# First chunk of a recurrent attention kernel: near blocks in a tile of their own, state by ScalarE, block results by VectorE

## The chip, the core and the metric

The kernel runs on one core of a Trainium2 chip. Its time is the device time of one execution in microseconds (us). A core has TensorE (PE in the rows; PEld is its loading of weights), VectorE (DVE), ScalarE (ACT), GpSimd (POOL) and SyncE (SP), which here issues all transfers; each engine works through its own instructions in order and waits on semaphores for the others.

## What is computed

A linear recurrent attention with decay, then two expert layers. Everything is float32.

```python
# r, k, v, w: batch 4, heads 8, 768 steps, head_dim 48; u: heads x head_dim
for t in range(S):
    cur = einsum('bhd,bhe->bhde', u[None] * kt, vt)
    y[:, :, t] = einsum('bhd,bhde->bhe', rt, state + cur)
    state = wt[:, :, :, None] * state + einsum('bhd,bhe->bhde', kt, vt)
x = y as 3072 tokens x 384
x = (sigmoid(x @ w_gate) * (x @ w_val)) @ w_out      # 384 -> 1536 -> 384
g = maximum(x @ w_in, 0);  out = (g * g) @ w_out2    # 384 -> 2048 -> 384
```

## The kernel before

The 768 steps are cut into 6 chunks of 128 steps; a chunk is worked on for 4 groups of two heads, and such a piece is a unit, n = 4 * chunk + group. Chunk 0 has only attention; from chunk 1 on, the attention of chunk c runs slot by slot (12 slots a unit, written out in the code) between the products of the first expert layer for the tokens of chunk c - 1. After chunk 5 the rest of the experts follows.

In a unit, steps are first joined in blocks of 4: VectorE forms products of r, k, w inside the blocks (`work_in_blocks`: the steps called `rw`, `ww`, `rww`, `kw`, `total`, `rF1` to `rF3`, `kG2` to `kG0`, and `rk0` to `rk3` with their `sums`, which give weights `a_blk`). TensorE transposes `rf`, `kg` and `tb` to `rd`, `kd` and `total`. Then come five levels, 2 to 6, that double the distance each time: ScalarE keeps copies of `rd` and `kd` for the level (`set_aside`: `rz`, masked by head, and `ks`), VectorE multiplies `rd`, `total` and `kd` by the decay of the half next to them (`next_level`), and TensorE multiplies `rz` by `ks` (`pair_level`). What lies in the 32x32 diagonal blocks (levels 2, 3, 4) is near, levels 5 and 6 are far. ScalarE copies the far blocks from PSUM to `att` (`take_far`), VectorE the near ones (`near_weights`); TensorE multiplies `att` by `vn`, adds `rd` by `state` (`attend`) and forms the new keys by values (`key_value`). `decay_state` and `next_state` on VectorE renew the state. The results inside blocks of 4 (`result_in_blocks`) need `sums` and the values `vt`: seven instructions, by GpSimd in chunk 0 and by VectorE afterwards.

In chunk 0 the units are pipelined by hand in `first_chunk` of each engine: while the levels of unit n run, VectorE does the block products of unit n + 1; ScalarE and VectorE also split the expert weights (`split_weights`, `weights_lo`) into a high and a low part. TensorE fills pauses with products whose result is not used (`stay_awake`). In the loop of the later chunks, `attention` says what each engine does in each slot, and `first_slots` is ScalarE's order for the first slots of a chunk. `feed` and `feed_lo` are the expert's part: `g_full` is the gate's sigmoid times the value, `g_hi` and `g_lo` its two parts.

SyncE issues loads in a fixed order (`early_window`): for unit n it waits for the block step of the unit whose buffers it reuses (unit n for n up to 2, else unit n + 1) and for ScalarE's `edges`, loads r, k, w of unit n + 2, waits for the last result in blocks of unit n, loads `vt` and `vn` of unit n + 1, and then two pieces of expert weights:

```python
sp.wait_ge(blk.sem, blk_all(used))
sp.wait_ge(edge_ready, used + 1)
load_rkw((n + 2) // G, (n + 2) % G)
sp.wait_ge(ysm.sem, ysm.after(n, 7))
load_vt((n + 1) // G, (n + 1) % G)
```

## Time and profile before

| | |
|---|---|
| median of 3 runs | 1104.69 us (1101.37 to 1105.49) |
| profiled execution | 1100.0 us, its span 1098.3 us |
| mean granted clock of TensorE | 0.99 of full |
| busy share of the span | TensorE 94%, VectorE 61%, ScalarE 46%, GpSimd 2% |

The profile is of one execution, with each instruction's start and duration; times inside it count from the start of its span. Busy shares are means over the whole span: in the first 90 us or so the engines stand quite differently, and each stretch has to be read by itself. In the timeline a group of neighbours of one kind is one row (x8), and brackets give the time for which the engine was idle ahead of it and who ended that.

### The profile page before, as it was taken

Reading aid. Unit: us, or ns where it says so; the run is one execution under the profiler, and the core shown is the slowest. Engines: PE = TensorE matmul, PEld = TensorE weight load, DVE = VectorE, ACT = ScalarE, POOL = GpSimd, SP = SyncE. Lnnn points to the kernel's source line nnn. Section 1 sums busy time; section 2 is a strip of 40 time slices with the busy share of each in tenths; the row PEclk is TensorE's granted clock in tenths of the full one; section 3 lists DMA queues with packets and bytes.
Section 4 is the critical chain, followed back from the end, with each engine's and each line's share of the span. In section 5 each row is a group of like instructions: output and inputs, shape, how many; then the busy total and the mean of one; then the engine's idle time right before and its main releaser. Section 6 shows DMA issues by size and latency. Waiting matters only on the chain.

```text
span 1098.3 us, 25728 instructions
## 1 busy us (share of the span) xinstructions
PE 1037.5 (94%) x10168; PEld 892.6 (81%) x10168; DVE 670.6 (61%) x1726; ACT 510.3 (46%) x1127; POOL 22.3 (2%) x54
## 2 busy tenths in 40 slices
PE   3776999999999999999999999999999999999996
PEld 3665778888878887888788888898999999998995
DVE  5897998788778778887886354333333333333332
ACT  3674665555555565565555444333332333333321
POOL 3310000000000000000000000000000000000000
PEclk9999999999999999999999999999999999999998
DMA  4521111211111111112110430102002020010100
GB/s 158 188 90 37 38 37 44 63 49 51 49 59 47 38 55 51 37 38 66 38 38 16 173 115 0 58 1 58 1 1 58 1 58 1 21 37 0 29 0 29
DMA packets 63587, 52.91 MB, mean 48 GB/s; under 512 B 27120, under 2 KB 55920, under 8 KB 63472
## 3 DMA queue, kind: packets, MB, share of 16 engines
q1 hardware_dynamic: 63472, 51.32, 15.4%
q8 instruction: 78, 1.28, 0.5%
q14 instruction: 37, 0.30, 0.1%
HBM read 41.88 MB, written 9.44 MB: 47 GB/s over the span
## 4 chain that ended last, share of the span: by engine, by line
PE 80%; DVE 8%; ACT 6%; issue 3%; SPq 1%; DMA 1%; DVEq 0%; ACTq 0%
PE psum L767 24%; PE psum L769 23%; PE psum L768 23%; ACT rz L950 3%; PE psum L619 3%; PE psum L611 2%; PE psum L697 1%; PE psum L702 1%; DVE rd L1274 1%; SPq L441 1%; PE psum L709 1%; DVE state L1328 1%; DVE w_lo L1409 1%; PE psum L748 1%; DVE att L1306 1%
## 5 line engine op out<-in xcount | busy, mean ns | idle before, releaser
L925 ACT CAST g_hi<-g_full 128x512 fp32r<-128x512 f32 x168 | 104.1, 620 | 228.6 <-DVE g_full L1421 151.8
L767 PE MATMUL psum<-x_hi,w_hi 128*128 128x512 f32 x432 | 177.4, 411 | 5.4 <-DVE g_full L1421 2.7
L1471 DVE SCALAR_TENSOR_TENSOR g_full<-psum,g_full 128x512 f32<-128x512 f32 x96 | 66.4, 692 | 184.7 <-ACT g_full L1159 184.7
L1409 DVE TENSOR_TENSOR g_lo<-g_full,g_hi 128x512 fp32r<-128x512 f32 x168 | 115.8, 689 | 89.2 <-ACT g_hi L925 89.2
L769 PE MATMUL psum<-x_hi,w_lo 128*128 128x512 f32 x432 | 169.6, 393 | 0.0
L768 PE MATMUL psum<-x_lo,w_hi 128*128 128x512 f32 x432 | 169.2, 392 | 0.0
L1159 ACT ACTIVATE g_full<-psum 128x512 f32<-128x512 f32 x96 | 57.3, 597 | 194.8 <-PE psum L769 194.8
L767 PE MATMUL psum<-w_hi,g_hi 128*128 128x384 f32 x384 | 129.4, 337 | 0.7 <-DVE g_lo L1409 0.7
L769 PE MATMUL psum<-w_hi,g_lo 128*128 128x384 f32 x384 | 129.5, 337 | 0.0
L768 PE MATMUL psum<-w_lo,g_hi 128*128 128x384 f32 x384 | 129.0, 336 | 0.0
L950 ACT ACTIVATE rz<-rd,head_mask 96x256 f32<-96x256 f32 x220 | 99.9, 502 | 19.7 <-DVE rd L1274 19.4
L767 PEld LDWEIGHTS psum<-x_hi,w_hi 128*128 128x128 f32 x432 | 81.5, 189 | 23.3 <-DVE g_full L1421 3.1
L769 PEld LDWEIGHTS psum<-x_hi,w_lo 128*128 128x128 f32 x432 | 81.5, 189 | 18.3
L768 PEld LDWEIGHTS psum<-x_lo,w_hi 128*128 128x128 f32 x432 | 81.8, 189 | 14.7
L767 PE MATMUL psum<-g_hi,w_hi 128*128 128x512 f32 x216 | 86.2, 399 | 0.0
L768 PE MATMUL psum<-g_lo,w_hi 128*128 128x512 f32 x216 | 84.3, 390 | 0.0
L769 PE MATMUL psum<-g_hi,w_lo 128*128 128x512 f32 x216 | 84.1, 389 | 0.0
L767 PEld LDWEIGHTS psum<-w_hi,g_hi 128*128 128x128 f32 x384 | 72.2, 188 | 5.3 <-DVE g_lo L1409 1.0
L768 PEld LDWEIGHTS psum<-w_lo,g_hi 128*128 128x128 f32 x384 | 72.1, 188 | 4.1
L769 PEld LDWEIGHTS psum<-w_hi,g_lo 128*128 128x128 f32 x384 | 72.0, 188 | 0.0
L1274 DVE TENSOR_TENSOR rd<-rd,total 96x256 f32<-96x256 f32 x110 | 46.1, 420 | 41.8 <-ACT rz L950 40.4
L1421 DVE TENSOR_TENSOR g_full<-g_full,psum 128x512 f32<-128x512 f32 x72 | 49.2, 683 | 27.7 <-PE psum L769 27.1
(139 smaller groups left out, 1824.8 us busy)
## 6 DMA issues: line engine op xcount, KB each, us to landing
w_raw<-in_moe_w_out SPq DMA_DIRECT2D x7, 768.0 KB, 6.9
vt<-in_v SPq DMA_DIRECT2D x48, 96.0 KB
vn<-in_v SPq DMA_DIRECT2D x48, 96.0 KB, 4.2
x_scratch<-x_out SPq DMA_DIRECT2D x18, 256.0 KB, 2.4
x_in<-x_scratch SPq DMA_DIRECT2D x6, 768.0 KB, 4.5
out_y<-o_sb SPq DMA_DIRECT2D x24, 192.0 KB
rt<-in_r SPq DMA_DIRECT2D x44, 96.0 KB
kt<-in_k SPq DMA_DIRECT2D x44, 96.0 KB
```

The source lines that it names most:

```text
L611: last = nc.tensor.transpose(psum[0:HD, bank, j * P:(j + 1) * P], src[:, j, :, :], ident[:, :])
L619: return mm(place, ks[l][:, b, s0:s1], rz[l][:, b, :, t0:t1], start=True, stop=True)
L767: mm(o, a_hi, b_hi, start=first, stop=False, skip_group_check=True)
L768: mm(o, a_hi, b_lo, start=False, stop=False, skip_group_check=True)
L769: return mm(o, a_lo, b_hi, start=False, stop=last, skip_group_check=True)
L925: return nc.scalar.copy(hi, src).then_inc(ready, 1)
L950: last = nc.scalar.activation(dst, src, ACT.Copy, scale=head_mask[:, head:head + 1])
L1159: nc.scalar.activation(g_full[:, f % 2, :], psum[:, h_bank(f), :], ACT.Relu).then_inc(relu_ready, 1)
L1274: tt(rv, rv, along(t[:, :, 0], [HD, x, h], 2), MUL).then_inc(lev_r.sem, 1)
L1409: return tt(lo, src, hi.bitcast(F32), SUB).then_inc(ready, 1)
L1421: tt(g_full[:, f % 2, :], g_full[:, f % 2, :], psum[:, VAL, :], MUL).then_inc(g_ready, 1)
L1471: nc.vector.scalar_tensor_tensor(g_full[:, f % 2, :], psum[:, h_bank(f), :], 0.0, g_full[:, f % 2, :], op0=ALU.max, op1=MUL).then_inc(q_re ...
```

## The change

Near blocks of chunk 0 go to a tile `near32` of their own, which holds for each 32 rows the 32 columns of their diagonal block. So one predicated copy over all 128 partitions serves a level: three in place of eight predicated and four plain ones; `near_mask` gets a third plane for level 4, and `near32` and the PSUM bank `FAR` are cleared at the start. TensorE multiplies the far part first and then the near part (`attend_early`), and leaves out the product with the state, which is zero in chunk 0. The first state, keys by values times the head mask, is written by ScalarE between levels 5 and 6. The results inside blocks are done by VectorE between `sums` and the near copies. In all later chunks the first unit's level 3 moves from slot 2 to slot 1, and `rk3` and `sums` from slot 1 to slot 2; on ScalarE `set_aside` of level 3 moves ahead of `g_hi`.

```diff
@@ constants, GpSimd
-        near_mask = at.put("near_mask", [P, 2, 16])
+        near_mask = at.put("near_mask", [P, 3, 16])
+        near32 = at.put("near32", [P, B, 2, 32])
...
-                for i, h in enumerate((4, 8)):
+                for i, h in enumerate((4, 8, 16)):
...
-            for n in range(G):
-                result_in_blocks(pool, nc.gpsimd.tensor_tensor, n, 0, n, 0)
-                result_in_blocks(pool, nc.gpsimd.tensor_tensor, n, 0, n, 1)
-                pool.wait_ge(ysm.sem, ysm.after(n, 7))
@@ TensorE
+            def attend_early(n):
+                at_least(pe, y_ready, n)
+                pe.wait_ge(vn_in[n % 2], 32 * (n // 2 + 1))
+                pe.wait_ge(far_ready, n + 1)
...
+                            product(q, b, h, att[:, b, h, 32 * q:32 * q + 32], slice(0, P), b + h == 0, False)
+                pe.wait_ge(near.sem, near.after(n, 12))
...
+                            last = product(q, b, h, near32[k, b, h, :], k, False, True)
+                last.then_inc(y_done, 1)
...
-                    attend(n, 0, n, Y_EARLY)
+                    attend_early(n)
@@ ScalarE
+            def first_state(n):
+
+                act.wait_ge(kv_done, n + 1)
+                act.wait_ge(clear_ready, 4)
+                for h in range(2):
+                    cols = slice(h * D, (h + 1) * D)
+                    kv = psum[0:HD, KV_EARLY, 0:B * HD].rearrange("p (b x) -> p b x", b=B)[:, :, cols]
+                    nc.scalar.activation(state[:, n, :, cols], kv, ACT.Copy, scale=head_mask[:, h:h + 1]
+                                         ).then_inc(sup.sem, 1 + h)
...
                     set_aside(n, 5)
+                    if n > 0:
+                        first_state(n - 1)
                     set_aside(n, 6)
...
                 take_kg(c * G, TR)
+                set_aside(c * G, 3)
                 feed(m, 0, 2)
-                set_aside(c * G, 3)
                 set_aside(c * G, 4)
@@ VectorE
+            def near_weights_early(n):
+
+                dve.wait_ge(lev_done, n + 1)
+                at_least(dve, y_done, n)
+                for i, (h, bank, cols) in enumerate(((4, MISC, slice(0, 128)), (8, MISC, slice(128, 256)),
+                                                     (16, FAR, far_16(0, B)))):
...
+                    if i == 2:
+                        dve.wait_ge(far_ready, n + 1)
+                    if i > 0:
+                        dve.wait_ge(near.sem, near.after(n, 4 * i))
+                    nc.vector.copy_predicated(place, mask, data).then_inc(near.sem, 4)
...
                     if g == 0:
                         next_level(n, 2)
-                    ahead("rk3", "sums")
+                        next_level(n, 3)
+                    else:
+                        ahead("rk3", "sums")
...
                     ahead(*G_STEPS)
-                    if n > 0:
-                        decay_state(n - 1, n - 1)
-                        next_state(n - 1, n - 1, KV_EARLY)
                     next_level(n, 6)
                     first = PAIR_STEPS if n + 1 < G else PAIR_STEPS[:3]
                     ahead(*first)
-                    near_weights(n)
+                    result_in_blocks(dve, tt, n, 0, n, 0)
+                    result_in_blocks(dve, tt, n, 0, n, 1)
+                    near_weights_early(n)
...
+            nc.vector.memset(near32[:, :, :, :], 0.0).then_inc(clear_ready, 1)
+            nc.vector.memset(psum[:, FAR, :], 0.0).then_inc(clear_ready, 1)
```

On VectorE, at the end of unit 1 of chunk 0, this stood between the sums for unit 2 (`a_blk`) and the first level of unit 2 (the second `rd` product):

```order
L1241 TENSOR_REDUCE a_blk<-pairs 128x20
L1306 COPY_PREDICATED att<-near_mask,psum 32x8x4x4 x4
L1306 COPY_PREDICATED att<-near_mask,psum 32x8x2x8 x4
L1311 COPY att<-psum 16x8x16 x4
L1409 TENSOR_TENSOR w_lo_63<-w_raw_62,w_hi_61 128x512 x3
L1274 TENSOR_TENSOR rd<-rd,total_90 96x64x4
```

And this stands there with the change:

```order
L1270 TENSOR_REDUCE a_blk<-pairs 128x20
L410 TENSOR_TENSOR y_blk<-vt,a_blk 128x2x4x48
L411 TENSOR_TENSOR vtmp<-vt,a_blk 128x2x144
L412 TENSOR_TENSOR vtmp<-vt,a_blk 128x2x96
L413 TENSOR_TENSOR vtmp<-vt,a_blk 128x2x48
L416 TENSOR_TENSOR y_blk<-y_blk,vtmp 128x2x3x48
L418 TENSOR_TENSOR y_blk<-y_blk,vtmp 128x2x2x48
L420 TENSOR_TENSOR y_blk<-y_blk,vtmp 128x96
L1358 COPY_PREDICATED near_114<-near_mask,psum 128x32x4
L1358 COPY_PREDICATED near_114<-near_mask,psum 128x16x8
L1358 COPY_PREDICATED near_114<-near_mask,psum 128x8x16
L1458 TENSOR_TENSOR w_lo_63<-w_raw_62,w_hi_61 128x512 x3
```

Twelve copies have become three, and seven products and sums of the block results have come ahead of them. Ahead of these, `decayed` and the two `state` products are gone from their place behind `kg`.

On ScalarE, in chunk 0's unit 2, these rows were the end of the levels (`rz_106` and `ks_101` are level 5, `rz_107` and `ks_102` level 6), before:

```order
L950 ACTIVATE rz_106<-rd,head_mask 96x4x64 x2
L957 COPY ks_101<-kd 96x256
L950 ACTIVATE rz_107<-rd,head_mask 96x4x64 x2
L957 COPY ks_102<-kd 96x256
L970 COPY rd_early<-psum 96x512
```

And with the change:

```order
L967 ACTIVATE rz_106<-rd,head_mask 96x4x64 x2
L974 COPY ks_101<-kd 96x256
L1060 ACTIVATE state<-psum,head_mask 96x4x48 x2
L967 ACTIVATE rz_107<-rd,head_mask 96x4x64 x2
L974 COPY ks_102<-kd 96x256
L987 COPY rd_early<-psum 96x512
```

The two activations that write the state have come between level 5 and level 6.

On VectorE, at the start of chunk 1, around the first `g_full` (later chunks have the same order), before:

```order
L1274 TENSOR_TENSOR rd<-rd,total_90 96x64x4
L1277 TENSOR_TENSOR total_91<-total_90 96x64
L1282 TENSOR_TENSOR kd<-kd,total_90 96x64x4
L1236 TENSOR_TENSOR pairs<-rww,kt 128x2x48
L1241 TENSOR_REDUCE a_blk<-pairs 128x20
L1421 TENSOR_TENSOR g_full<-g_full,psum 128x512
L1409 TENSOR_TENSOR g_lo<-g_full,g_hi 128x512
```

And with the change:

```order
L1303 TENSOR_TENSOR rd<-rd,total_90 96x64x4
L1306 TENSOR_TENSOR total_91<-total_90 96x64
L1311 TENSOR_TENSOR kd<-kd,total_90 96x64x4
L1303 TENSOR_TENSOR rd<-rd,total_91 96x32x8
L1306 TENSOR_TENSOR total_92<-total_91 96x32
L1311 TENSOR_TENSOR kd<-kd,total_91 96x32x8
L1470 TENSOR_TENSOR g_full<-g_full,psum 128x512
L1265 TENSOR_TENSOR pairs<-rww,kt 128x2x48
L1270 TENSOR_REDUCE a_blk<-pairs 128x20
L1458 TENSOR_TENSOR g_lo<-g_full,g_hi 128x512
```

The three products of level 3 have come ahead of `g_full`, and `rk3` (the `pairs` row) and `sums` behind it, between it and `g_lo`.

## Rows read from the trace of the kernel before

**Rows 1.** Stretches: us, busy PE, PEld, DVE, ACT, POOL (instructions), PEclk, DMA share, GB/s

```profile
28.00:32.00 4.00, 4.00 (x32) 3.35 (x31) 2.71 (x7) 1.73 (x7) 0.00 (x0) 0.50 0.28 88
...
88.00:90.00 2.00, 1.51 (x7) 1.55 (x8) 1.97 (x4) 0.39 (x1) 0.00 (x0) 0.50 0.13 29
```

**Rows 2.** Timeline of GpSimd: start us, us, engine, line, instruction, count [idle before]

```profile
2.43 4.34 POOL L588 TENSOR_SCALAR_AFFINE_SELECT near_mask<-near_mask 32x16 f32<-32x16 f32 x16
```

**Rows 3.** Timeline of VectorE, 10 to 42 us (units 0 and 1)

```profile
10.24 0.36 DVE L1213 TENSOR_TENSOR rw<-rt,wt 128x192 f32<-128x192 f32 x1 [6.63 <-DMA wt<-in_w]
...
12.43 0.55 DVE L1211 TENSOR_TENSOR pairs<-rt,kt 128x384 f32<-128x384 f32 x1
...
21.58 0.79 DVE L1277 TENSOR_TENSOR total<-total 96x8 f32<-96x8 f32 x1
...
26.92 0.41 DVE L1274 TENSOR_TENSOR rd<-rd,total 96x256 f32<-96x256 f32 x1
...
32.37 2.56 DVE L1306 COPY_PREDICATED att<-near_mask,psum 32x128 f32<-32x128 int32 x8 [1.63 <-ACT att L994]
...
36.23 0.80 DVE L1274 TENSOR_TENSOR rd_early<-rd_early,total 96x256 f32<-96x256 f32 x1
```

**Rows 4.** Timeline of VectorE, 55 to 73 us (unit 2)

```profile
55.50 0.41 DVE L1274 TENSOR_TENSOR rd<-rd,total 96x256 f32<-96x256 f32 x1
...
61.36 0.55 DVE L1319 TENSOR_TENSOR decayed<-state,total 96x384 f32<-96x384 f32 x1
...
62.67 0.41 DVE L1274 TENSOR_TENSOR rd<-rd,total 96x256 f32<-96x256 f32 x1
...
66.64 2.56 DVE L1306 COPY_PREDICATED att<-near_mask,psum 32x128 f32<-32x128 int32 x8
...
70.50 2.12 DVE L1409 TENSOR_TENSOR w_lo<-w_raw,w_hi 128x512 fp32r<-128x512 f32 x3
72.54 0.41 DVE L1274 TENSOR_TENSOR rd_early<-rd_early,total 96x256 f32<-96x256 f32 x1
```

**Rows 5.** Timeline of ScalarE, unit 2

```profile
60.55 0.91 ACT L950 ACTIVATE rz<-rd,head_mask 96x256 f32<-96x256 f32 x2 [0.26 <-DVE rd L1274]
...
65.47 1.06 ACT L994 COPY att<-psum 32x128 f32<-32x128 f32 x4
```

**Rows 6.** Timeline of VectorE, chunk 2

```profile
218.10 0.55 DVE L409 TENSOR_TENSOR y_blk<-vt,a_blk 128x384 f32<-128x384 f32 x1
...
219.37 0.68 DVE L1409 TENSOR_TENSOR g_lo<-g_full,g_hi 128x512 fp32r<-128x512 f32 x1
...
221.09 1.92 DVE L1306 COPY_PREDICATED att<-near_mask,psum 32x128 f32<-32x128 int32 x6
```

**Rows 7.** Timeline of SyncE, transfers issued in the first chunk

```profile
24.31 3.04 SPq L441 DMA_DIRECT2D wt<-in_w  x2
...
38.53 3.15 SPq L441 DMA_DIRECT2D wt_early<-in_w  x2
...
89.73 1.39 SPq L441 DMA_DIRECT2D wt<-in_w  x2
```

**Rows 8.** Timeline of all engines, start of chunk 1

```profile
96.60 0.56 DVE L1211 TENSOR_TENSOR pairs<-rt,kt 128x384 f32<-128x384 f32 x1 [4.83 <-DMA wt<-in_w]
...
100.21 1.15 DVE L1241 TENSOR_REDUCE a_blk<-pairs 128x20 f32<-128x960 f32 x1
101.28 0.68 DVE L1421 TENSOR_TENSOR g_full<-g_full,psum 128x512 f32<-128x512 f32 x1
...
102.02 0.50 PE L767 MATMUL psum<-x_hi,w_hi 128*128 128x512 f32 x1 [2.67 <-DVE g_full L1421]
...
108.69 1.52 PE L619 MATMUL psum<-rz,ks 96*32 96x128 f32 x67 [2.29 <-ACT ks L957]
```

**Rows 9.** Timeline of all engines, chunk 2 before the pair products

```profile
214.70 0.42 DVE L1274 TENSOR_TENSOR rd<-rd,total 96x256 f32<-96x256 f32 x1 [0.74 <-ACT rz L950]
...
216.41 0.81 PE L619 MATMUL psum<-rz,ks 96*32 96x128 f32 x27 [1.39 <-ACT ks L957]
```

More of the change, by code:

```diff
@@ L555, in _ @@
             sp.wait_ge(o_stored, ((NC - 1) * B + J) * 16)
-        CONST_DONE = 22
+        CONST_DONE = 30
         @block.gpsimd
@@ L704, in attend, with product @@
                                       start=False, stop=True, skip_group_check=True)
+                last.then_inc(y_done, 1)
[3 more added lines that the diff above has]
+                pe.wait_ge(far_ready, n + 1)
+                def product(q, b, h, weights, k, first, last):
+                    rows = slice(32 * q, 32 * q + 32)
+                    return mm(psum[rows, Y_EARLY, b * HD + h * D:b * HD + (h + 1) * D], weights,
+                              vn[k, n % 2, b, h * D:(h + 1) * D], start=first, stop=last, skip_group_check=True)
+                for b in range(B):
+                    for h in range(2):
+                        for q in range(4):
+                            product(q, b, h, att[:, b, h, 32 * q:32 * q + 32], slice(0, P), b + h == 0, False)
+                pe.wait_ge(near.sem, near.after(n, 12))
+                for b in range(B):
+                    for h in range(2):
+                        for q in range(4):
+                            k = slice(32 * q, 32 * q + 32)
+                            last = product(q, b, h, near32[k, b, h, :], k, False, True)
                 last.then_inc(y_done, 1)
@@ L1034, in attention @@
                     take_y(n, c, g)
+            def first_state(n):
+                act.wait_ge(kv_done, n + 1)
+                act.wait_ge(clear_ready, 4)
+                for h in range(2):
+                    cols = slice(h * D, (h + 1) * D)
+                    kv = psum[0:HD, KV_EARLY, 0:B * HD].rearrange("p (b x) -> p b x", b=B)[:, :, cols]
+                    nc.scalar.activation(state[:, n, :, cols], kv, ACT.Copy, scale=head_mask[:, h:h + 1]
+                                         ).then_inc(sup.sem, 1 + h)
             def first_chunk():
@@ L1342, in attention @@
                         next_level(n, 2)
-                    ahead("rk3", "sums")
+                        next_level(n, 3)
+                    else:
+                        ahead("rk3", "sums")
                 elif slot == 2:
-                    if g > 0:
+                    if g == 0:
+                        ahead("rk3", "sums")
+                    else:
                         next_level(n, 2)
@@ L1348, in attention @@
                     ahead(*F_STEPS)
-                    next_level(n, 3)
+                    if g > 0:
+                        next_level(n, 3)
                     ahead(*G_STEPS)
```

9 lines of the change are left out of this document (6 added, 3 removed).

## The prediction, made before the changed kernel ran

> **What bounds the kernel now.** I read the page first and then the timeline of the first 110 us, because all that the change touches in full lies there. From about 92 us on TensorE is fed with the large products of the first expert layer and hardly stops; before that it waits. So in the first chunk the question is not what TensorE does but which engine keeps it waiting.
>
> In the timeline of VectorE (DVE in the rows) the first chunk is a cycle. I take as its mark the first `rd` product of a unit (level 2 of `next_level`). Unit 2 starts at 55.50 us and unit 3 at 72.54 us: 17.04 us a unit [rows 4]. In this cycle VectorE has almost no pause. The levels end in the product of level 6 at 62.67, ahead of which stand `decayed` and `next_state` from 61.36 on; then come the pair products and their sums, then the near blocks from 66.64 to 70.50 (3.86 us for 8 predicated copies and 4 plain ones), then three `w_lo` products, then the next unit [rows 4]. No wait is noted ahead of the near blocks in unit 2, though it was close: ScalarE's last `att` copies end at 66.53 [rows 5]. In unit 0 VectorE does wait for them, 1.63 us [rows 3]. So the cycle is VectorE's. Unit 1 lasts 19.27 us (36.23 to 55.50), 2.23 us more than unit 2 with the same instructions [rows 3, 4]. GpSimd's work on `y_blk` and `vtmp` ran beside its first levels, whereas in unit 2 it ran beside the copies out of PSUM. The same is to be seen in unit 0: from 21.58 to 26.92 VectorE takes 5.34 us for one `total` product, one `kd` product and eleven block products, while eleven such products alone took 2.19 us (10.24 to 12.43) [rows 3].
>
> What follows the first chunk is bound by a load. The r, k, w blocks of unit 5 are requested only when `sums` of unit 4 is done; the last pair of their transfers is issued from 89.73 to 91.12, and VectorE resumes at 96.60, after 4.83 us of waiting for the DMA [rows 7, 8]. It has to do the block products of unit 5 before `g_full` of the first step at 101.28, and TensorE waits 2.67 us for that, and 2.29 us more for ScalarE's copies of level 6 ahead of 108.69 [rows 8]. Chunk 2 shows that second wait again, 1.39 us, released by ScalarE's `ks`, whose level 5 product on VectorE had waited 0.74 us for `rz` [rows 9].
>
> **Constants.** Eight more selections on GpSimd: 16 took 4.34 us and ended at 6.77 [rows 2], so 8 cost 2.2 us and end at about 9.0. VectorE's first product waits for the DMA until 10.24 [rows 3]. The two added memsets fall in VectorE's 6.63 us of idle time there. Cost nothing, with 1.2 us left; without that cover it would be at most those 2.2 us.
>
> **State by ScalarE.** VectorE loses `decayed` and the two `next_state` products, 1.31 us (61.36 to 62.67). But its level 6 product also needs `rz` of level 6, and ScalarE now does the two state activations ahead of it. ScalarE was idle from 60.29 to 60.55 [rows 5]. No row has an activation of 96x192 out of PSUM. Bounds: the pair of `rz` (96x256 each) takes 0.91 us [rows 5], above which I see no reason to go; half of it, 0.45, is the floor. By elements, 0.68; I take 0.7. Then `rz` starts at 60.99, ends at 61.90, and level 6 starts at 61.95 in place of 62.67: **0.7 us less** a unit for units 1 to 3 (0.5 to 1.0).
>
> By the Trainium skill, "VectorE: DVE Perf Modes", section on the TRN2 errata, ScalarE needs 172 cycles and one for each element out of PSUM at 1.2 GHz, so 0.30 us for each of the two, 0.61 together, and the gain would be 0.8 by it.
>
> TensorE gains as well: its transposition of `tb` for the next unit waits for the state, which now is there about a microsecond earlier, so ScalarE's copies of the far blocks end before VectorE gets to need them, at its third predicated copy.
>
> **Results inside blocks by VectorE.** In later chunks VectorE does the seven instructions already: from 218.10 to 221.09 with one `g_lo` between them, whose 0.68 us costs about 0.6 in the queue [rows 6]: **2.4 us more** a unit. They stand between `sums` and the near blocks, behind which nothing else on VectorE can run. The load of `vt` was earlier than that in each unit.
>
> **Near blocks.** Twelve instructions become three predicated copies, each over 128 partitions with 128 elements a partition. The eight of now are 32 partitions by 128 elements and take 2.56 us, 0.32 each with their waits [rows 4]. No row has one over 128 partitions. If partitions are free, three cost 1.0 us; if each costs what its four parts cost, 3.84 us. I take 1.0, since the `pairs` product over 128 partitions with 384 elements takes 0.55 us [rows 3], far from four times anything. **2.85 us less** a unit.
>
> **GpSimd out of the way.** In unit 0 the stretch of 5.34 us falls to 2.19 and about 0.43 for the two level products: 2.7 us less; the wait of 1.63 us for ScalarE goes too, since the results of blocks stand in its place. Unit 1 gets back its 2.23 us.
>
> **The sum in the first chunk.** Unit 0: 2.7 + 1.6 + 2.85 - 2.4 = 4.75. Unit 1: 2.23 + 0.7 + 2.85 - 2.4 = 3.4. Unit 2: 1.15. Unit 3: 1.15. Together 10.4 us.
>
> **What is late next: the loads.** SyncE's queue works in order, and `vt` of unit 1 is requested only after the results of unit 0. Unit 1 now starts at 36.23 - 4.75 = 31.5. It needs `wt` of unit 2 for `rw`, 0.8 us later, at 32.3. That load was issued until 27.35 [rows 7], and the time from the last issue to use was 5.5 us after 91.12 [rows 7, 8], so it lands at 32.9 or a little after: a wait of 0.6 to 1.1 us. Results of unit 0 are ready at 30.5, in place of a request at 27.4, so all behind it on SyncE comes 3.1 us later: `wt_early` of unit 3, issued until 41.68 [rows 7], now until 44.8, lands at 50.3. Unit 2 starts at 55.50 - 4.75 - 3.4 + 0.6 = 47.95 and needs it at 48.8: a wait of 1.5. Together **2.2 us lost** (0 to 4, as the queue is freer or fuller). The loads for unit 4 land some 3 us before use. 10.4 - 2.2 = 8.2 us.
>
> **Chunk 1.** `sums` of unit 4 is 8.2 us earlier, hence the load of unit 5 and VectorE's start on it. Level 3 now stands ahead of `g_full`, and `sums` (and `rk3`) behind it. Level 3 adds about 0.8 us of its own and waits some 0.8 us for ScalarE's pair of `rz`, 0.91 us [rows 5], which can only start once level 2's product is there. `rk3` and `sums` leave that place: `sums` started at 100.21 and `g_full` 1.07 us later [rows 8], 1.35 with `rk3`. So `g_full` comes about 0.25 later after the load than it did. Afterwards levels 4 to 6 find less in their way: 0.69 us of idle time ahead of `g_lo` is filled, and ScalarE can do its second sigmoid ahead of level 5's `rz` instead of in between. I reckon 0.55 back at the pair products, and the wait of 2.29 us bears it. 8.5 us.
>
> **Chunks 2 to 5.** The same turn, worth about 0.5 us of the 1.39 us of idle time before the pair products [rows 9]: 2.0 us for four, bounds 0 and 5.6.
>
> **Sum: 10.5 us.** The profiled execution took 1100.0 us (span 1098.3), which would become 1089.5 (span 1087.8). The median of the three runs is 4.7 us above that execution; from it I get 1094.2, and state 1094.
>
> **Rivals.**
> *Half clock after the longer wait (15%).* TensorE reaches the first large product sooner than `g_full` of chunk 1: the front of TensorE gains the 8.2 us and about 2 us from the half clock it has now at 88 to 90 us (0.50 in that stretch) [rows 1], so its wait grows from 2.67 [rows 8] to about 4.9 us. Half clock also stood after an idle stretch in unit 0, 28 to 32 us [rows 1]. If it falls for 4 us ahead of `g_full` or behind it, where TensorE is the bound, it costs 2 us; twice, 4 us: 1098.
> The Trainium skill, "TensorE: Matmul & The Clock Gate", Part 1, says that the throttled state is the default and activity releases it; by that rule the longer wait makes this likelier, the shorter waits in the units less so.
> *More is given (15%).* The loads land in time (2.2 back) and chunks 2 to 5 give 1 us each (2 more): 1090.
> *The wide predicated copy costs by partitions (10%).* Then the near blocks gain nothing: four times 2.85 is gone, 11.4, and with it the waits for loads, 2.2: gain 10.5 - 11.4 + 2.2 = 1.3 us: 1103, no change. Against it: other instructions' durations do not show the partitions.
> *Slower (4%).* Level 3 ahead of `g_full` in every chunk makes ScalarE's `rz` a gate for the expert's first step, and TensorE waits for `g_full` each time as it does at 102.02 [rows 8]. It would have to cost 3.2 us in each of five chunks to end 5.5 us above before (16 us in all). The whole of level 3 with ScalarE's pair is some 2.3 us, and TensorE now runs through that place in chunk 2. At 3.2 us: 1110.
>
> **How the numbers follow.** Likeliest, 56%: 1094, own range 1090.5 to 1098 by the bounds of the state (1.0), the loads (2), the chunks (2) and the runs themselves, which lie 4 us apart. The range 1088 to 1100 takes in the second and third case and leaves out the fourth and the last, and some of the tails. A measurement of this kernel tells about 0.5% (5.5 us) from no change: faster, below 1099.2, 84%; same 12%; slower 4%.
>
> **What would show it.** Right: VectorE's units of 15.9 us for unit 2 without the wait for a load, wide predicated copies of 0.3 us, level 6 about 6.45 us after level 2, a wait of VectorE for `wt` in units 1 and 2 of about 1 us each, `g_full` of chunk 1 near 93.3 us, and TensorE's wait before the pair products of chunk 2 below 1 us. Wrong: wide copies near 1.3 us; a wait for ScalarE's far copies in the near blocks; the load of unit 5 landing later than 89 us; half clock in more than 10 us of the first 110.

## The result, and the profile after

| | before | after |
|---|---|---|
| median, same chip | 1103.51 us (4 runs) | 1088.25 us (1087.57 to 1089.46, 4 runs) |
| ratio after to before | | 0.9868, 95% interval 0.9845 to 0.9891 |
| profiled execution, its span | 1100.0, 1098.3 us | 1088.1, 1086.3 us |

The change is faster by 1.3%, some 15 us in the medians and 11.9 us in the two profiled executions. The prediction said 1094 (1088 to 1100). The measured median lies at the lowest edge of that range, 0.25 us inside it, and below the 1090.5 to 1098 given for the likeliest case. Several steps held. The sum against the profiled execution said 1089.5 and 1088.1 came; the step from there to the median, 4.7 us added, was wrong. Of all executions below, one, of e10, took 1475.6 us at a granted clock of 0.66 of full and is left out of that experiment's numbers.

VectorE in the first chunk, after the change (the timeline; start us, us, then line and operation, and in brackets the idle time ahead and who ended it):

```profile
21.47 0.16 DVE L1306 TENSOR_TENSOR total<-total 96x8 f32<-96x8 f32 x1
...
24.13 0.41 DVE L1303 TENSOR_TENSOR rd<-rd,total 96x256 f32<-96x256 f32 x1
...
27.87 0.55 DVE L410 TENSOR_TENSOR y_blk<-vt,a_blk 128x384 f32<-128x384 f32 x1
...
30.32 1.11 DVE L1358 COPY_PREDICATED near<-near_mask,psum 128x128 f32<-128x128 int32 x3
31.34 0.41 DVE L1303 TENSOR_TENSOR rd_early<-rd_early,total 96x256 f32<-96x256 f32 x1
...
34.09 0.36 DVE L1242 TENSOR_TENSOR rw<-rt,wt 128x192 f32<-128x192 f32 x1 [1.87 <-DMA wt<-in_w]
...
48.32 0.41 DVE L1303 TENSOR_TENSOR rd<-rd,total 96x256 f32<-96x256 f32 x1
...
54.64 0.42 DVE L1303 TENSOR_TENSOR rd<-rd,total 96x256 f32<-96x256 f32 x1 [0.38 <-ACT rz L967]
...
61.71 0.31 DVE L1358 COPY_PREDICATED near<-near_mask,psum 128x128 f32<-128x128 int32 x1 [0.18 <-DVE near L1358]
61.92 1.89 DVE L1458 TENSOR_TENSOR w_lo<-w_raw,w_hi 128x512 fp32r<-128x512 f32 x3
63.72 0.41 DVE L1303 TENSOR_TENSOR rd_early<-rd_early,total 96x256 f32<-96x256 f32 x1
...
75.64 0.35 DVE L1257 TENSOR_TENSOR pairs<-rw,kt 128x192 f32<-128x192 f32 x1
...
86.32 0.56 DVE L1240 TENSOR_TENSOR pairs<-rt,kt 128x384 f32<-128x384 f32 x1 [5.36 <-DMA wt<-in_w]
...
91.08 0.68 DVE L1470 TENSOR_TENSOR g_full<-g_full,psum 128x512 f32<-128x512 f32 x1
```

Read it against [rows 3], [rows 4] and [rows 8]. From the small `total` product to `rd` in unit 0 it was 5.34 us and is 2.66 (21.47 to 24.13), with nothing of GpSimd beside it. The block results take 2.45 us (27.87 to 30.32). The three wide predicated copies hold VectorE for 1.02 us together (30.32 to 31.34), 0.34 each over 128 partitions, where each narrow one of 32 partitions cost 0.32. From level 2 to level 6 in unit 2 it is 6.32 us (48.32 to 54.64), 7.17 before. The first level of unit 1 starts at 31.34 in place of 36.23, that of unit 2 at 48.32 in place of 55.50, that of unit 3 at 63.72 in place of 72.54: unit 2 lasts 15.40 us in place of 17.04. In front of the near copies a wait too short for the view goes as well: in unit 2 they began 1.31 us after the start of the sums before (65.33 to 66.64, held by ScalarE's far copies), and now the next instruction follows after 1.07. The block products of unit 5 begin at 86.32 in place of 96.60, `g_full` at 91.08 in place of 101.28.

Of the gain of 12.0 us in the span, 10.3 us is thus there when the load for chunk 1 lands.

ScalarE in unit 2 (the same view), for [rows 5]:

```profile
53.02 0.72 ACT L1060 ACTIVATE state<-psum,head_mask 96x192 f32<-96x192 f32 x2
53.63 0.90 ACT L967 ACTIVATE rz<-rd,head_mask 96x256 f32<-96x256 f32 x2
...
58.80 1.06 ACT L1011 COPY att<-psum 32x128 f32<-32x128 f32 x4
```

The pair of state activations takes 0.72 us from first start to last end, and the next activation starts 0.61 us behind the first (53.02 to 53.63), so this is what `rz` of level 6 is held back by. The last far copy ends at 59.86. VectorE's near copies, the third of which needs it, start only at 60.83, with the block results ahead of them; before, the far copies ended 0.1 us ahead of their use.

The prediction had the far copies come earlier in the unit, as TensorE waits less for the state. That is so where TensorE has its full clock: they end 9.55 and 9.56 us after the start of unit 2 in e7 and e12, 11.03 in the kernel before and 11.05 in e6, where VectorE writes the state again. In the execution shown here half clock fell into unit 2 (48.2 to 55.0 us) and it is 11.54 us.

The transfers that SyncE issues, for [rows 7]:

```profile
24.67 3.77 SPq L442 DMA_DIRECT2D wt<-in_w  x2
30.43 1.10 SPq L448 DMA_DIRECT2D vt<-in_v  x2
...
39.48 3.33 SPq L442 DMA_DIRECT2D wt_early<-in_w  x2
...
79.70 1.10 SPq L442 DMA_DIRECT2D wt<-in_w  x2
```

`wt` of unit 2 is issued until 28.44, where 27.35 had been taken from the kernel before, and used at 34.09, 5.65 us later, after a wait of 1.87 us. `wt_early` of unit 3 is issued until 42.81, not 44.8 as forecast, and is there in time. The last pair is issued until 80.80 and VectorE resumes 5.52 us later, 5.48 before.

TensorE at the start of chunk 1 and before the pair products of chunks 1, 2 and 5, for [rows 8] and [rows 9], and its granted clock (columns as in [rows 1]):

```profile
91.81 0.50 PE L784 MATMUL psum<-x_hi,w_hi 128*128 128x512 f32 x1 [4.32 <-DVE g_full L1470]
...
97.98 2.06 PE L616 MATMUL psum<-rz,ks 96*32 96x128 f32 x128 [0.22 <-ACT ks L974]
...
205.94 1.15 PE L616 MATMUL psum<-rz,ks 96*32 96x128 f32 x64 [0.83 <-ACT ks L974]
...
510.97 1.15 PE L616 MATMUL psum<-rz,ks 96*32 96x128 f32 x64 [0.90 <-ACT ks L974]
```

```profile
48.00:52.00 4.00, 4.00 (x79) 3.48 (x78) 3.75 (x15) 3.23 (x10) 0.00 (x0) 0.52 0.96 255
88.00:92.00 4.00, 0.19 (x1) 0.19 (x2) 3.39 (x14) 1.62 (x4) 0.00 (x0) 1.00 0.04 9
92.00:96.00 4.00, 4.00 (x11) 3.15 (x11) 3.64 (x12) 2.75 (x7) 0.00 (x0) 0.57 0.00 0
```

TensorE waits 4.32 us for `g_full` where it waited 2.67, and the granted clock is 0.57 right behind that wait: mostly the lower of its two levels, 1.2 in place of 2.4 GHz. That stretch cost nothing in the end. The pair products behind it start 6.90 us after `g_full` (91.08 to 97.98), in place of 7.41 (101.28 to 108.69), and TensorE waits for them 0.22 us in place of 2.29: what it lost at half clock came out of that wait. With 3.4 us of half clock there the distance is 6.9 us, and it is 6.9 without it too (e3, e8). Where half clock lasted 6.8 us it is more, 7.93 in e2 and 7.54 in e6.

The half clock of 48.2 to 55.0 us, in unit 2, cost nothing to be seen either: unit 2 lasts 15.40 us with it and 15.35 in e7 without.

Before the pair products of chunk 2 TensorE waits 0.83 us in place of 1.39. These stand 10.5 us earlier than before (216.41), those of chunk 5 start 12.4 us earlier than before, where the row was

```profile
523.39 2.06 PE L619 MATMUL psum<-rz,ks 96*32 96x128 f32 x128 [1.46 <-ACT ks L957]
```

### The profile page after: what moved, and what is told of

The parts are those of the page before. It is cut to its first block, busy times and chain, and to the rows that moved or that the text cites. A ratio compares the mean times of both kernels' runs of the same rounds, so it can differ in the third digit from the quotient of the medians.

```text
span 1086.3 us, 25957 instructions
## 1 busy us (share of the span) xinstructions
PE 1037.5 (96%) x10296; PEld 892.2 (82%) x10296; DVE 660.1 (61%) x1711; ACT 512.1 (47%) x1133; POOL 6.2 (1%) x34
## 4 chain that ended last, share of the span: by engine, by line
PE 80%; DVE 8%; ACT 5%; issue 3%; DMA 2%; SPq 2%; DVEq 0%; ACTq 0%
PE psum L784 24%; PE psum L786 23%; PE psum L785 23%; ACT rz L967 3%; PE psum L616 2%; SPq L442 2%; PE psum L608 1%; PE psum L692 1%; DVE rd L1303 1%; DMA wt<-in_w 1%; PE psum L697 1%; PE psum L726 1%; PE psum L765 1%; DVE w_lo L1458 1%; DVE g_lo L1458 1%
```

## Experiments

**The account under test (A)** is the prediction's: VectorE's queue is the cycle of the first chunk, the load of unit 5 hands its gain on, and the order of the later chunks gives some 2 us. Each expectation names the rivals. A second theory, **C**, was formed after the first eight: the executions of the kernel before scatter over 6 us and those of the changed one over 2, because ScalarE's far copies come late to VectorE's near blocks whenever TensorE is at half clock in the first chunk.

Four measurements of the kernel before, on different occasions, gave medians of 1103.51, 1102.42, 1101.91 and 1101.53. Each experiment's ratio is to the one made beside it: e1 to e4 with 1102.42, e5 to e8 with 1101.91, e9 to e12 with 1101.53. Where an experiment of a later group is set against e2, the difference is one of ratios and so carries the scatter of both, plus or minus some 2.5 us.

**e1, e2: the two kernels again, unchanged.**

> The kernel before, unchanged, for a second profile of it. My sum was made against one execution of 1100.0 us, while the runs beside it took 1101.4 to 1105.5. Theory A (the sum is right, and the profiled execution was a lucky one in where half clock fell): the new profile has the same instructions at the same distances in VectorE's units (19.3 and 17.0 us) and the load stall of chunk 1 near 4.8 us, and what is longer is seen as more than the 13.6 us of half clock of the first profile, or as waits for loads. Theory B (something else grows with the profiled distances): units of another length. Ratio to before 1.000.

> The changed kernel, unchanged, for a second profile and more runs: 1088 us. Theory A: VectorE's units of 17.0, 15.4 us as in the first profile, and a wait for the load of unit 2 near 1.9 us. If that wait differs by more than 0.5 us from profile to profile, the loads' landing is what scatters.

The kernel before: 1101.64 us (1099.43 to 1105.57, 12 runs), ratio 0.9999 (0.9988 to 1.0010). The changed one: 1088.29 (1087.33 to 1088.66, 4 runs), ratio 0.9874 (0.9856 to 0.9892). So the gain is 14 us in the median, and the execution profiled before, 1100.0, was one of the quick ones: of 19 runs of this kernel beside e1, one was quicker. The changed kernel's executions lie within 2 us of its profiled one. e1's profile was again of a quick execution (1099.43 us), so it can't show what the longer ones have more of. Its distances are those of the first, as theory A has it: 19.42 us for unit 1, 17.04 for unit 2. In e2 the wait for the load of unit 2 is 1.77 us, 1.87 in the first profile.

**e3, e4: the two halves of the change apart.** e3 is the kernel before with the later chunks' order alone, e4 the changed kernel with the old order there:

```diff
@@ e3: VectorE, later chunks (and set_aside(c * G, 3) ahead of feed on ScalarE)
                     if g == 0:
                         next_level(n, 2)
-                    ahead("rk3", "sums")
+                        next_level(n, 3)
+                    else:
+                        ahead("rk3", "sums")
```

> The kernel before with only the order at the start of the later chunks changed (level 3 ahead of g_full, sums behind it, ScalarE's set_aside of level 3 ahead of g_hi). Theory A (order is worth what the profile shows): first chunk as before, g_full of chunk 1 about 4.8 us after the load instead of 4.7, TensorE's wait before the pair products 0.8 to 1.1 us instead of 1.4 in chunks 2 to 5, so 0.5 us a chunk: 2 to 2.5 us less, ratio 0.998. Rival (the order is what brings the part of the gain that my sum missed): 4 us or more less, ratio 0.996 or lower. Rival on the other side: no change.

> The changed kernel with the old order at the start of the later chunks: only chunk 0 is changed. Theory A: 2 to 2.5 us above the changed kernel, 1090.5, ratio 0.988 to before; VectorE's near blocks of unit 3 end at 75.7 us as in the changed kernel; TensorE waits 1.4 us before the pair products of chunks 2 to 5. Rival: same time as the changed kernel, when these waits cost nothing.

e3: 1097.87 us (1096.8 to 1099.6, 8 runs), ratio 0.9965 (0.9953 to 0.9976), 3.9 us faster by the ratio. e4: 1092.06 (1089.88 to 1093.97, 6 runs), ratio 0.9911 (0.9894 to 0.9928), 9.8 us faster. The halves add up (13.7 against 13.9 together, all by the ratios). The order of the later chunks is worth nearly 4 us, where 2 to 2.5 had been expected (ratio 0.998, outside the interval of e3), so the number of the rival, 4 us or more, is the nearer one. The waits came as A said, 0.83 to 1.06 us in e3 and 1.39 to 1.57 in e4. One place where the rest comes from shows in e4 (its TensorE, chunk 2, and the granted clock there):

```profile
206.35 1.99 PE L616 MATMUL psum<-rz,ks 96*32 96x128 f32 x128 [1.39 <-ACT ks L974]
208.26 0.79 PE L784 MATMUL psum<-x_hi,w_hi 128*128 128x512 f32 x1
208.86 0.63 PE L785 MATMUL psum<-x_lo,w_hi 128*128 128x512 f32 x1
209.28 0.63 PE L786 MATMUL psum<-x_hi,w_lo 128*128 128x512 f32 x1
...
212.60 0.39 PE L785 MATMUL psum<-x_lo,w_hi 128*128 128x512 f32 x1
212.83 0.40 PE L786 MATMUL psum<-x_hi,w_lo 128*128 128x512 f32 x1
```

```profile
204.00:208.00 4.00, 2.53 (x117) 1.91 (x118) 3.27 (x10) 2.45 (x8) 0.00 (x0) 1.00 0.02 4
208.00:212.00 4.00, 4.00 (x45) 3.17 (x36) 3.84 (x13) 2.29 (x7) 0.00 (x0) 0.57 0.22 67
```

Behind the wait of 1.39 us and the pair products the clock is at its lower level, and the 512-column products follow each other at 0.43 us in place of 0.23. Nine of them take 3.75 us (208.26 to 212.01), where nine at full clock take 2.1: 1.7 us lost in a stretch in which TensorE is the bound. By the distance from these pair products to those of the next chunk, a chunk with such a stretch lasts 1.0 to 1.8 us longer. Over all fourteen profiles of this study there are 56 such waits in chunks 2 to 5. With the old order (six profiles) all 24 are between 1.39 and 1.65 us, and three are followed by such a stretch. With the new order (eight profiles) 28 are at most 1.19 us and none is followed by one; the other four are 1.37 to 1.61 us, one with such a stretch. So the shorter wait gives 0.5 us a chunk, and spares in some executions up to 1.7 us more: (3 x 1.7) / 6 = 0.85 us on average. The 0.5 shows in every profile: from the pair products of chunk 4 to those of chunk 5 it is 101.5 or 101.6 us in all six with the old order and 100.9 or 101.0 in all eight with the new. With 0.5 us in each of five chunks that makes up to 3.3 of the 3.9. With three stretches in six profiles the second part is an estimate, not a measured effect.

**e5: the block results given back to GpSimd.** The changed kernel with them there and not on VectorE:

```diff
+            for n in range(G):
+                result_in_blocks(pool, nc.gpsimd.tensor_tensor, n, 0, n, 0)
+                result_in_blocks(pool, nc.gpsimd.tensor_tensor, n, 0, n, 1)
...
-                    result_in_blocks(dve, tt, n, 0, n, 0)
-                    result_in_blocks(dve, tt, n, 0, n, 1)
```

> The changed kernel with the results inside blocks of chunk 0 by GpSimd again. Theory A (VectorE is the cycle, and GpSimd beside it slows two-input products): VectorE loses 2.4 us a unit, but GpSimd now runs beside the near copies, w_lo and the first levels in every unit, since near copies take 1 us only; I expect 2 to 2.7 us of slower products in each of units 1 to 3 and 2.7 in unit 0, so chunk 0 ends within 2 us of the changed kernel: 1087 to 1090. The near copies now follow the sums and may wait for ScalarE's far copies. Rival (GpSimd slows nothing, and the move to VectorE costs 2.4 us a unit): 1080 or less, units of 13 us.

1091.17 us (1089.97 to 1092.44, 4 runs), ratio 0.9899 (0.9885 to 0.9914): 2.8 us slower than e2 by the ratios. The rival (1080 or less) falls. But A had expected 1087 to 1090, and that is missed by 1.2 us. VectorE's timeline shows the costs:

```profile
32.52 0.30 DVE L1363 COPY_PREDICATED near<-near_mask,psum 128x128 f32<-128x128 int32 x1 [1.01 <-ACT att L1016]
...
37.64 0.66 DVE L1311 TENSOR_TENSOR total<-total 96x32 f32<-96x32 f32 x1
...
64.75 0.69 DVE L1363 COPY_PREDICATED near<-near_mask,psum 128x128 f32<-128x128 int32 x2 [2.19 <-PE psum L621]
66.60 0.30 DVE L1363 COPY_PREDICATED near<-near_mask,psum 128x128 f32<-128x128 int32 x1 [1.16 <-ACT att L1016]
66.81 2.90 DVE L1461 TENSOR_TENSOR w_lo<-w_raw,w_hi 128x512 fp32r<-128x512 f32 x3
```

Small products beside GpSimd's take 0.66 us in place of 0.18, the three `w_lo` products 2.90 in place of 1.89; and with no block results ahead of them the near copies wait 1.0 to 1.2 us for ScalarE's far copies. They wait for TensorE as well, 2.19 us in unit 2, which is at half clock there:

```profile
56.00:60.00 4.00, 3.56 (x57) 3.18 (x58) 3.51 (x16) 2.92 (x8) 0.00 (x0) 0.51 0.30 94
60.00:64.00 4.00, 4.00 (x39) 3.45 (x38) 2.53 (x7) 0.75 (x2) 0.00 (x0) 0.63 0.72 175
```

Against the changed kernel unit 0 ends 2.1 us later, unit 1 is 0.3 shorter, unit 2 is 4.1 longer (19.50 us) and unit 3 up to its `w_lo` products 2.2 shorter, and the load of unit 5 is used 4.0 us later (90.28). So A's picture of slower products in every unit holds in part only. In unit 2 they are there (level 6 comes 8.59 us after level 2 in place of 6.32), but the waits for TensorE and ScalarE are the larger part of its loss; in unit 3 GpSimd has nothing left to do, and the work saved is a gain. What e5 would cost without the half clock of unit 2 isn't known.

How GpSimd slows VectorE can be read from one row of the kernel before (GpSimd's timeline, its first product in unit 0):

```profile
21.47 0.88 POOL L409 TENSOR_TENSOR y_blk<-vt,a_blk 128x384 f32<-128x384 f32 x1 [14.70 <-DVE a_blk L1241]
```

It ends at 22.35. VectorE's `total` product, which started at 21.58 beside it and takes 0.16 us alone, ends at 22.37 [rows 3]: it is stretched to GpSimd's end, not by a share. The Trainium skill, "SBUF — State Buffer", "SBUF: two separate sides", describes the port pair that the two engines share as an exclusive lock held for a whole instruction, which a VectorE instruction needs when both its inputs lie in SBUF; the row agrees. In unit 2 of the kernel before GpSimd's seven products ran beside VectorE's copies out of PSUM, and eight of those took the usual 2.56 us [rows 4].

**e6: the state given back to VectorE.**

```diff
-                    if n > 0:
-                        first_state(n - 1)
@@ VectorE, ahead of level 6
+                    if n > 0:
+                        decay_state(n - 1, n - 1)
+                        next_state(n - 1, n - 1, KV_EARLY)
```

> The changed kernel with decay and state by VectorE again in chunk 0. Theory A: level 6 starts 7.1 us after level 2 in place of 6.3, so 0.8 us more in each of units 1 to 3, 2.4 us: 1090.7. TensorE's transposition of tb waits for the state again. Rival (ScalarE's two activations only move the wait, nothing gained): 1088.3, level 6 at the same distance.

```profile
48.93 0.41 DVE L1301 TENSOR_TENSOR rd<-rd,total 96x256 f32<-96x256 f32 x1
...
56.10 0.41 DVE L1301 TENSOR_TENSOR rd<-rd,total 96x256 f32<-96x256 f32 x1
...
65.11 0.41 DVE L1301 TENSOR_TENSOR rd_early<-rd_early,total 96x256 f32<-96x256 f32 x1
```

Level 6 comes again 7.17 us after level 2 (48.93 to 56.10), and the unit lasts 16.18 us in place of 15.40: 0.8 a unit, as reckoned. The time is 1089.55 us (1089.23 to 1090.88, 4 runs), ratio 0.9885 (0.9871 to 0.9900): 1.2 above e2 by the ratios, where three times 0.8 would be 2.4 and the profile has unit 5 begin 2.35 later. The time can't tell A (2.4) from the rival (0), as the intervals take in both. The distance in the profile does: the rival wanted it unchanged.

**e7, e8: the loads asked for sooner.** In e7 SyncE waits for the last reader of the buffers, `rk3`, in place of `sums`, and VectorE waits for the sums of the unit before ahead of its next `rk0` (left out of the diff below). In e8 unit 3 also does `rk2` and `rk3` ahead of its block results:

```diff
-                sp.wait_ge(blk.sem, blk_all(used))
+                sp.wait_ge(blk.sem, blk_after(used, "rk3"))
@@ e8 only, VectorE
-                    first = PAIR_STEPS if n + 1 < G else PAIR_STEPS[:3]
+                    first = PAIR_STEPS if n + 1 < G else PAIR_STEPS[:5]
```

> The changed kernel, where SyncE requests r, k, w as soon as the last product that reads them is done (rk3), not after the sums behind it, in chunk 0. Theory A (loads bind at unit 1 and at the start of chunk 1): VectorE's wait for wt in unit 1 falls from 1.8 to about 0.7 us, the load of unit 5 is requested 1.15 us earlier, and g_full of chunk 1 comes 2.2 us earlier: 1086. Rival (the landing is bound by the DMA queues' traffic, not by the request): waits unchanged, 1088.3.

> As the kernel with loads before the sums, and in unit 3 rk2 and rk3 of unit 4 stand ahead of the block results, so that the load of unit 5 is requested some 4.6 us earlier than in the changed kernel, for 0.5 us on the way to the near blocks. Theory A (TensorE's wait of 4.3 to 4.5 us for g_full in chunk 1 is the load's): that wait falls below 0.5 us, and the time by 5 us: 1083. Rival (TensorE's own way to the first large product, or VectorE's splitting of x, binds next to it): 1 to 2 us less only.

e7: 1085.42 us (1084.76 to 1086.38, 5 runs), ratio 0.9849 (0.9837 to 0.9862). e8: 1082.41 us (1081.63 to 1083.99, 5 runs), ratio 0.9824 (0.9811 to 0.9837). By the ratios e7 is 2.8 us below e2 and e8 5.5 us, the fastest kernel of the study; e8 is 3.0 us below e7, which was measured beside it. Its VectorE and TensorE at the start of chunk 1:

```profile
81.09 0.56 DVE L1241 TENSOR_TENSOR pairs<-rt,kt 128x384 f32<-128x384 f32 x1 [0.98 <-DMA wt<-in_w]
...
85.86 0.68 DVE L1471 TENSOR_TENSOR g_full<-g_full,psum 128x512 f32<-128x512 f32 x1
...
92.77 1.15 PE L616 MATMUL psum<-rz,ks 96*32 96x128 f32 x64 [1.63 <-ACT ks L974]
```

The wait for the load is 0.98 us where it was 5.36, `g_full` comes 5.2 us earlier, and TensorE no longer waits for it: its next wait is for level 6. The request for unit 5 went out at 72.02 in place of 77.38, 5.4 us earlier, and the end moved by 5.5. This shows that chunk 1's load is where the gain of the first chunk passes on to the rest, though e7's edit moves the requests of the other units too. From e7 to e8, where only unit 3 differs, `g_full` moves by 4.2 us (90.04 to 85.86) and the median by 3.0.

e7's own gain isn't wholly explained. Its `g_full` comes 1.04 us earlier than the changed kernel's, where 2.2 was expected, and yet the time fell by 2.8, though with the 2.5 of scatter said above; in the profile another 1.0 us is there at the pair products of chunk 2 (203.86), and why stays open. In unit 1 the wait is 1.64 us, where 0.7 was expected, and e4, e6 and e12, which lack the edit, have 1.55 to 1.61. The request did go out 1.9 us earlier (19.33 in place of 21.24), but the two `kt` transfers behind it then took 3.77 us to issue in place of 2.20, and `wt` was issued from 24.69 on, as without the edit (24.67). For that load the rival holds: an earlier request did not bring an earlier landing.

**e9: the kernel before, with the block results by VectorE alone.**

```diff
-            for n in range(G):
-                result_in_blocks(pool, nc.gpsimd.tensor_tensor, n, 0, n, 0)
-                result_in_blocks(pool, nc.gpsimd.tensor_tensor, n, 0, n, 1)
-                pool.wait_ge(ysm.sem, ysm.after(n, 7))
@@ VectorE, ahead of near_weights(n)
+                    result_in_blocks(dve, tt, n, 0, n, 0)
+                    result_in_blocks(dve, tt, n, 0, n, 1)
```

> The kernel before, with the results inside blocks of chunk 0 done by VectorE between sums and the twelve near copies, and nothing else changed. Theory A (VectorE is the cycle of chunk 0, and GpSimd's products slow VectorE's beside them) expects of VectorE: unit 0 loses 2.7 us of slowed products and the 1.6 us wait for ScalarE and pays 2.4, so 1.9 earlier; unit 1 level (2.2 back, 2.4 paid); units 2 and 3 about 2 us later each, less than 2.4 where GpSimd had slowed the copies. The load of unit 5 lands about 2 us later than before and the time ends 0 to +3 us from before, 1.5 taken. The rival, that GpSimd was free beside VectorE, expects four times 2.4 less the wait of 1.6: 8 us slower. If near copies no longer wait for ScalarE in any unit, the scatter of the times should be less than that of before.

```profile
34.16 0.42 DVE L1270 TENSOR_TENSOR rd_early<-rd_early,total 96x256 f32<-96x256 f32 x1
...
53.56 0.41 DVE L1270 TENSOR_TENSOR rd<-rd,total 96x256 f32<-96x256 f32 x1
...
72.58 0.41 DVE L1270 TENSOR_TENSOR rd_early<-rd_early,total 96x256 f32<-96x256 f32 x1
...
98.99 0.56 DVE L1207 TENSOR_TENSOR pairs<-rt,kt 128x384 f32<-128x384 f32 x1 [4.96 <-DMA wt<-in_w]
```

Unit 1 starts 2.1 us earlier than before (36.23), unit 2 1.9 earlier (55.50), unit 3 even (72.54), and the block products of unit 5 2.4 later (96.60). The time is 1103.73 us (1102.14 to 1106.14, 12 runs), ratio 1.0018 (1.0007 to 1.0028): 2.0 us slower, within the expected 0 to 3. So this third of the change, by itself, loses. The near copies wait for ScalarE in one unit only (0.25 us), and the scatter is still 4 us: the first mark against C.

**e10 to e12: more and less of TensorE's filling.** `stay_awake` 22 and 11 in place of 13 and 5 (e10, on before), 4 in place of 13 (e11 on before, e12 on the changed kernel):

```diff
-                        stay_awake(Y_EARLY, 13)
+                        stay_awake(Y_EARLY, 4)
```

> The kernel before, with more of the products whose result is not used in chunk 0 (22 in place of 13 in one place of each unit, 11 in place of 5 in the other), so that TensorE has shorter pauses there. Theory C (the scatter of before, 1099.4 to 1105.6, comes from stretches at half clock in chunk 0 in which ScalarE's far copies come late for VectorE's near blocks) expects a median near 1100 and a smaller scatter, if the granted clock stays full in chunk 0. Its rival, that the median of before lies above its profiled execution for reasons outside chunk 0 or because the added products delay the useful ones, expects 1102 or more.

> The kernel before, with 4 in place of 13 of the products whose result is not used in one place of each unit of chunk 0, so that TensorE idles longer and is more often at half clock there. Theory C expects more waits of VectorE for ScalarE's att copies in chunk 0 and a median 1 to 5 us above before. If VectorE alone sets chunk 0, the time stays within 1 us.

> The changed kernel, with 4 in place of 13 of the products whose result is not used in one place of each unit of chunk 0. Theory C, by which the block results on VectorE leave ScalarE's far copies over 2 us of slack, expects no wait of VectorE for the far copies and a time within 1 us of the changed kernel (1088.3), clearly less than the same edit costs the kernel before. The rival, that half clock hurts both alike, expects the same loss in both.

e10: 1101.50 us (1099.65 to 1103.95, 11 runs), ratio 1.0000 (0.9988 to 1.0011). e11: 1102.13 (1100.24 to 1103.49, 11 runs), ratio 0.9996 (0.9986 to 1.0006). e12: 1087.63 (1086.82 to 1087.74, 4 runs), ratio 0.9864 (0.9846 to 0.9881). C had expected near 1100 for e10, with less scatter, and 1 to 5 us more for e11. On the kernel before the edit did what it was meant to: in e11 the granted clock in the first chunk is this,

```profile
20.00:40.00 20.00, 12.35 (x204) 10.80 (x204) 17.86 (x47) 11.11 (x29) 8.30 (x12) 0.69 0.68 230
40.00:60.00 20.00, 15.34 (x355) 13.56 (x354) 18.80 (x59) 13.51 (x36) 6.19 (x10) 0.79 0.50 158
60.00:80.00 20.00, 15.33 (x344) 13.42 (x343) 18.72 (x62) 13.74 (x36) 4.01 (x7) 0.83 0.34 102
```

and in e10 it is 0.91, 1.00 and 1.00 in the same stretches. Little follows from it: VectorE is busy for 18.7 to 18.9 of 20 us in the last two stretches of both kernels. What C describes does happen, VectorE waits 0.32, 0.15 and 0.96 us for ScalarE's far copies in e11 and the load of unit 5 is used at 97.90 in place of 96.45 in e10, but that is not to be seen in the medians. **C falls** as the cause of the scatter. Half clock in the first chunk is nearly free in the kernel before, since VectorE sets the pace there; it is not free everywhere, as unit 2 of e5 shows. e12 tests nothing: its edit brought no more half clock to the first chunk (31.1 to 34.6 and 61.9 to 65.3 us, 6.9 in all) than the changed kernel's own 6.8.

What C was to explain, the scatter of the kernel before, does go with half clock somewhere: of its 59 executions measured beside the experiments, the 14 with a mean granted clock of 0.983 or less have a median of 1103.6 us, the 17 with 0.988 or more one of 1101.2. It may be the half clock of the later chunks: the new-order kernels e2, e3, e5, e6, e7, e8 and e12 lie within 1 to 3 us each, the old-order ones e1, e4, e9, e10 and e11 within 3 to 6 (with more runs each, which widens it). That was not tested by an experiment of its own and stays open.

## Why the prediction was right, and where it was not

By its own steps:

- **VectorE is the cycle, GpSimd is in its way.** This was right. In unit 0 2.7 us are given back (5.34 to 2.66), and the near copies' wait of 1.63 us is gone. e9 shows both alone, and e11 that TensorE is not the bound in the kernel before. In e5 TensorE was the bound of one unit.
- **Near blocks, 2.85 us less.** This was right: 3.86 became 1.02. The term had no row of a wide predicated copy, and the nearest row, a wide product, told the right end of the range.
- **Results by VectorE, 2.4 more.** This was right: 2.45, and again in e9.
- **State by ScalarE, 0.7 less.** It gave 0.85 (7.17 to 6.32), and 0.8 when undone in e6. The pair took 0.72 us, but what counts in the queue is the 0.61 from its first start to the next instruction's. An estimate by the Trainium skill, "VectorE: DVE Perf Modes", its section on the TRN2 errata, was 0.61 for the pair and 0.8 for the gain; the trace agrees, with 0.61 from start to start and 0.85.
- **The units.** 4.75, 3.4, 1.15 and 1.15 were forecast. Without the wait for the load they gave 4.9, 4.2, 1.6 and 1.2, 11.9 in place of 10.4. In unit 2 the state gave 0.15 more, the `w_lo` products, which had been slowed too, came at 1.89 in place of 2.12, and 0.24 came from the short wait ahead of the near copies. Unit 1 has the same, and while VectorE waits for the load there, ScalarE catches up: from level 2 to level 6 it is 6.09 us without the wait, less than unit 2's 6.32.
- **The loads, 2.2 lost in two waits.** Wrong in its parts, near in the sum: the first wait is 1.87 us, not 0.6 to 1.1, the second, for unit 3, is not there. The 5.5 us from the last issue to use had been read at the start of chunk 1, where 13 of the 14 profiles have 5.4 to 5.5; in unit 1 of the kernels with the changed first chunk it is 5.65 to 6.33, in the profile shown behind an issue that was itself 1.1 us later. SyncE was taken to be late by what its request is late; but behind the later request `vt` and `vn` took less time to issue, and `wt_early` was out 2 us sooner than reckoned.
- **Chunk 1.** `g_full` comes 4.76 us after the load, 4.68 before: 0.08 later, forecast 0.25. It stands at 91.08, not 93.3, since the units gave more and only one load was waited for. The 0.55 reckoned back at the pair products came as 0.51 (7.41 to 6.90).
- **Half clock after the longer wait.** The rival's premise came true, a wait of 4.32 us (4.9 forecast) and 0.57 granted behind it [rows 1, 8], but not its price of 2 us: the wait ahead of the next pair products fell from 2.29 to 0.22 us and took it up. Only a second stretch costs, up to 1.0 us in e2. The sign set for it, half clock in more than 10 us of the first 110, was just met with 10.2 us, as many as in the kernel before. By the rule that activity releases the throttle (the Trainium skill, "TensorE: Matmul & The Clock Gate", Part 1) the stretch behind the wait was to be expected, and the trace agrees; so do all nine profiles in which TensorE waited 2.77 us or longer for that `g_full`, and one of the three with 2.59 to 2.67 us.
- **Chunks 2 to 5, 2.0 us.** In the profile it is 1.8: the gain is 10.63 us at the last pair products of chunk 1 (187.95 before, 177.32 now) and 12.42 at those of chunk 5. At those of chunk 2 it is 10.47, though the wait there is 0.56 shorter, and what took that back isn't known. In the median the order gives more, by e3 and e4: the prediction priced the shorter wait alone, and not the half clock that now and then followed the longer one.
- **From 1089.5 to 1094.** This step failed. It took the 4.7 us by which the kernel before's median lay above its profiled execution over to the changed kernel. But the changed kernel's median lies 0.2 us above its own. The offset belonged to that one quick execution, to the old order's scatter and to the three runs at hand, not to the measurement: the four medians named under Experiments lie 1.5 to 3.5 us above it. It makes 4.4 of the 5.8 us by which 1094 is off; the other 1.4 are the sum's.

A better version of the step would have been to state both ends, 1094.2 from the median and 1089.5 from the profiled execution, and to lean on neither.

That the range held owes something to luck. 1088.25 is 0.25 us inside it, and the case nearest in number, "more is given" with 1090, came with other terms than its own: one load was waited for after all, and chunks 2 to 5 gave 0.5 us each in the profile, not 1. It was the units that gave 1.5 us more.

## What to carry to other kernels

Where one engine's queue sets the pace of a stretch, price each edit by that queue alone: three edits here gave 2.85, 0.8 and minus 2.4 us a unit, and a part that loses when alone (e9) can be what gives another engine's results the time that they need (e5). Then follow the gain to the next thing that ends a wait, here one request for a load, and move that request: with the edits of e7 and e8, a few lines, it was worth 5.5 us. A sum made against one profiled execution gives a difference; the offset between that execution and the median need not be carried over.

## What the runs showed of the hardware

- A predicated copy over 128 partitions and 128 elements took 0.28 to 0.31 us, and so did one over 32 partitions: the partitions cost nothing here.
- A VectorE product of 0.16 us, begun beside a GpSimd product, ended with it, 0.79 us long; copies out of PSUM beside GpSimd were not slowed.
- Two activations of 96x192 out of PSUM took 0.72 us together, and the next instruction started 0.61 us behind the first.
- A wait of TensorE for 1.37 to 1.65 us ahead of a short burst of pair products was followed by half clock in 4 of 28 cases in chunks 2 to 5, and a chunk with such a stretch lasted 1.0 to 1.8 us longer; waits up to 1.19 us were not in 28 cases. Behind the first `g_full`, where a later wait for ScalarE of 2 us took it up, the same half clock cost nothing.
- Issuing two transfers on SyncE's queue took from 1.10 to 3.77 us in the same kernel, and VectorE went on 5.4 to 5.5 us after the last of them at the start of chunk 1 in 13 of 14 profiles (5.84 us in e12).
